# The order of sixteen units at the head of a three-stage kernel: tile by tile in place of interleaved

### Which function is being tuned?

```python
f = lower_bound + (1 - lower_bound) * sigmoid(f_logit)
h = f[:, t] * h + (1 - f[:, t]) * x[:, t]      # for each token t; y[:, t] = h
x = y.reshape(6080, 256)
h = x @ w_in;  x = maximum(0.01 * h, h) @ w_out          # first MLP
h = x @ w_in2; return where(h > 0, h, exp(minimum(h, 0)) - 1) @ w_out2
```

### What was edited?

The units go in the order (0, 0) ... (0, 7), (1, 0) ... (1, 7). Before, they went (0, 0) to (0, 3), then (1, 0), (0, 4), (1, 1), (0, 5), (1, 2), (0, 6), (1, 3), (0, 7), then (1, 4) to (1, 7). With it the loads of weight blocks are put in another order on the queue, the splits of `w_in1` and `w_out1` blocks go one per unit, and the splits of the first five blocks of sums go to units 10 to 14, one per unit (before: to units 6, 8, 10, 12 and 14).

```diff
-    LEAD = 4
     def unit(i):
-        if i < LEAD:
-            return 0, i
-        if i >= UNITS - LEAD:
-            return 1, i - H
-        p = (i - LEAD) // 2
-        return (0, p + LEAD) if (i - LEAD) % 2 else (1, p)
+        return divmod(i, H)
@@ loads
             load_a(4)
+            load_w_out(4)
             load_a(5)
             load_scan(1)
-            load_w_out(4)
+            load_w_out(5)
             load_a(6)
-            load_w_out(5)
             load_w_out(6)
-            load_w_in(0)
             load_a(7)
             load_w_out(7)
+            load_w_in(0)
@@ ScalarE, unit_extra
                 if i == 1:
                     first_split(2)
-                    split_a(3)
-                    split_w_out(1)
                 if i == 2:
                     first_split(3)
-                    split_w_out(2)
-                if i == 3:
-                    split_w_out(3)
-                if i >= 3 and i % 2 and (i + 5) // 2 < H:
-                    split_a((i + 5) // 2)
-                if i >= 4 and i % 2 == 0 and i // 2 + 2 < H:
-                    split_w_out(i // 2 + 2)
+                if 1 <= i < H - 2:
+                    split_a(i + 2)
+                if 1 <= i < H:
+                    split_w_out(i)
@@ ScalarE's loop over units, and VectorE's unit_after
-                if 6 <= i and i % 2 == 0:
-                    split_w_in((i - 6) // 2)
+                if H + 2 <= i < UNITS - 1:
+                    split_w_in(i - H - 2)
@@ VectorE, unit_extra
-                if i >= 3 and i % 2 and (i + 5) // 2 < H:
-                    split_a((i + 5) // 2)
-                if i >= 4 and i % 2 == 0 and i // 2 + 2 < H:
-                    split_w_out(i // 2 + 2)
+                if 2 <= i < H - 2:
+                    split_a(i + 2)
@@ VectorE, unit_after
-                if i < LEAD:
+                if i < H:
                     split_w_out(i)
```

### What did one profiled run look like?

How to read it: one execution, slowest core, us unless ns; L and a number is a source line. 1 busy time by engine, 2 the same in 40 slices (tenths; PEclk the granted TensorE clock), 3 DMA queues, 4 the chain that set the end, 5 groups by cost and what they waited for, 6 DMA issues and landing times.

```text
span 1005.5 us, 12388 instructions
## 1 busy us (share of the span) xinstructions
PE 996.9 (99%) x4365; PEld 819.7 (82%) x4365; DVE 815.4 (81%) x1062; ACT 618.3 (61%) x953; POOL 45.1 (4%) x69
## 2 busy tenths in 40 slices
PE   8999999999999999999999999999999999999998
PEld 5888888888788888888878888888888888888886
DVE  7574888788788788788889888888888888888785
ACT  8654645545544644556676666766676767666664
POOL 0132110000000000012210000000000000000000
PEclk9999999999999999999999999999999999999999
DMA  5402100200300300103130110010011011001001
GB/s 187 159 29 104 63 1 19 106 1 0 125 1 1 121 5 1 63 11 104 43 115 1 35 49 1 1 58 25 1 42 42 1 43 41 1 1 42 1 1 42
DMA packets 18174, 42.41 MB, mean 42 GB/s; under 512 B 1728, under 2 KB 8896, under 8 KB 18112
## 3 DMA queue, kind: packets, MB, share of 16 engines
q1 hardware_dynamic: 17968, 41.62, 11.9%
q10 hardware_dynamic: 144, 0.00, 0.0%
HBM read 29.16 MB, written 12.45 MB: 41 GB/s over the span
## 4 chain that ended last, share of the span: by engine, by line
PE 96%; DVE 3%; ACT 1%; issue 0%; DMA 0%; DVEq 0%; ACTq 0%
PE y_ps L1059 17%; PE y_ps L1060 17%; PE y_ps L1061 17%; PE a_ps L1051 8%; PE a_ps L1052 8%; PE a_ps L1050 8%; PE c_ps L1050 4%; PE c_ps L1051 4%; PE c_ps L1052 4%; PE b_ps L1051 2%; PE b_ps L1052 2%; PE b_ps L1050 2%; PE a_ps L1108 1%; PE a_ps L1107 1%; PE a_ps L1109 1%; DVE g_lo L857 0%
## 5 line engine op out<-in xcount | busy, mean ns | idle before, releaser
L1059 PE MATMUL y_ps<-g_hi,w_out_hi 128*128 128x506 f32 (+1 forms) x760 | 296.8, 391 | 1.9 <-DVE w_out_lo L724 1.1
L1060 PE MATMUL y_ps<-g_lo,w_out_hi 128*128 128x506 f32 (+1 forms) x760 | 296.1, 390 | 0.0
L1061 PE MATMUL y_ps<-g_hi,w_out_lo 128*128 128x506 f32 (+1 forms) x760 | 296.1, 390 | 0.0
L1059 PEld LDWEIGHTS y_ps<-g_hi,w_out_hi 128*128 128x128 f32 x760 | 143.2, 188 | 35.0 <-DVE g_lo L857 2.3
L1061 PEld LDWEIGHTS y_ps<-g_hi,w_out_lo 128*128 128x128 f32 x760 | 143.2, 188 | 29.6
L1060 PEld LDWEIGHTS y_ps<-g_lo,w_out_hi 128*128 128x128 f32 x760 | 143.3, 188 | 29.1
L529 ACT CAST g_hi<-e 128x1012 fp32r<-128x1012 f32 (+1 forms) x87 | 91.1, 1047 | 101.0 <-DVE e L843 99.9
L1052 PE MATMUL a_ps<-x_hi,w_in_lo 128*128 128x506 f32 (+1 forms) x352 | 137.2, 390 | 0.0
L1051 PE MATMUL a_ps<-x_lo,w_in_hi 128*128 128x506 f32 (+1 forms) x352 | 137.2, 390 | 0.0
L1050 PE MATMUL a_ps<-x_hi,w_in_hi 128*128 128x506 f32 (+1 forms) x352 | 137.0, 389 | 0.0
L857 DVE TENSOR_TENSOR g_lo<-e,g_hi 128x1012 fp32r<-128x1012 f32 (+1 forms) x87 | 105.4, 1212 | 6.7 <-ACT g_hi L529 1.8
(11 more groups left out here) (144 smaller groups left out, 1471.7 us busy)
## 6 DMA issues: line engine op xcount, KB each, us to landing
w_in_raw<-w_in SPq DMA_DIRECT2D x16, 256.0 KB, 3.0
mid<-result SPq DMA_DIRECT2D x8, 506.0 KB, 3.4
x_in<-mid SPq DMA_DIRECT2D x4, 1012.0 KB, 5.2
outT<-result SPq DMA_DIRECT2D x8, 506.0 KB, 3.3
f_in<-f_logitT SPq DMA_DIRECT2D x6, 506.0 KB, 4.7
x_in<-xT SPq DMA_DIRECT2D x6, 506.0 KB, 5.5
c<-w_in SPq DMA_DIRECT2D x8, 256.0 KB, 5.2
result<-w_out SPq DMA_DIRECT2D x8, 256.0 KB, 6.0
```

Of the source, the lines that this page charges most:

```text
L1059: nc.tensor.matmul(out, w_out_hi[:, p, at], hi, start=(p == 0 and j == 0), stop=False)
L1060: nc.tensor.matmul(out, w_out_hi[:, p, at], lo, start=False, stop=False)
L1061: last = nc.tensor.matmul(out, w_out_lo[:, p, at], hi, start=False, stop=(p == H - 1 and j == 1))
```

### How long did it take before?

| quantity | value |
|---|---|
| time, median of 3 | 1007.24 us |
| profiled execution: time, span | 1007.28 us, 1005.5 us |
| PE (matmul) busy | 996.9 us, 99% of the span, 4365 matmuls |
| DVE / ACT / POOL busy | 815.4 us / 618.3 us / 45.1 us |
| granted TensorE clock | 0.999 |
| chain that ended last | PE 96%, DVE 3%, ACT 1% |
| ACT copy of 128x506, mean | 583 ns |
| ACT cast of 128x1012, mean | 1047 ns |
| DMA between 30 and 35 us | 309 GB/s, 0.96 of the engines' time |
| DMA between 40 and 45 us | 0 GB/s |

### Faster or slower?

The edit hardly moved the run time (+0.42%).

The changed kernel takes 1011.27 us (median of 4, 1010.68 to 1013.13) against 1007.15 us (median of 4, 1006.64 to 1007.84): 4.12 us more, ratio 1.0042 with a 95% interval of 1.003 to 1.0054. It is slower, clear of noise.

A forecast was written before the change was run, and what follows sets the result against it. The prediction took TensorE to bound the kernel where the change acts. It summed 1007.2 + 1.6 (late load at unit 4) + 2.2 (ring of w_in blocks) = 1011.0 us, range 1008.2 to 1013.4.

The forecast's parts named there:

- the ring: Single buffer of w_in blocks, units 10 to 14: 7.4 us a turn against 5.44 a unit, about 2.2 us lost near 97.
- the late load: At unit 4's down products: VectorE's split comes 2.1 us later against 0.42 us slack, a stall of about 1.6 us.
- Nothing to win: TensorE's matmuls already run back to back and their number stays the same; chance of faster 0.03.
- The strongest way to the other side: Loads land early enough for unit 4, GpSimd takes 2.4 us a turn: 1007.4 us; chance of within 0.2% was 0.22.
- The two losses: TensorE's stalls at unit 4, about 1.6 us, and near 97 us, about 2.2 us, summed onto 1007.2 us.

### Why was the prediction right?

The forecast was 1011.0 us (1008.2 to 1013.4), slower with 0.75; measured 1011.27. The main cause is the ring of one buffer for the blocks of `w_in1` from which GpSimd forms sums: with one split per unit in place of one per two units, a turn of load, sums and splits (6.0 to 7.6 us) is longer than a unit (5.44 us), ScalarE, which works in order, stands behind it, and TensorE loses 2.8 us at 95 to 102 us. A second buffer for these blocks alone brought 1011.27 us down to 1008.42 us, and the new placement of the splits alone, in the kernel before, made the same three pauses (2.85 us). The smaller cause is a late load at 42 us, worth 1.05 to 1.3 us by the medians.

The mechanisms were right; that the sum came within 0.3 us is partly luck. It had 1.6 us for the late load and 2.2 for the ring; by the medians they are 1.05 to 1.3 and 2.85 to 3.1 us, so one term was too large and the other too small.

- *Nothing to win, since TensorE is already packed.* Right. It made as many matmuls in as much busy time, and with both waits taken away the changed order took 1007.14 us against 1007.10 us before.
- *The ring loses about 2.2 us, for its fourth turn ends near 98.9 us and TensorE wants the banks near 97.* Right in mechanism, sized 0.6 us low. A turn was taken as 7.4 us, with 3.4 us for GpSimd in each; GpSimd took 3.5, 2.3, 3.2 and 1.8 us, and the mean turn was 6.9 us. TensorE came for the banks earlier than was said, too: in the kernel before the matmul that needs them started at 95.67 us. With the new placement alone the fourth turn ended at 96.84 us, so both ends of the sum lay late, by 2.1 and 1.3 us, and their difference came out near by luck. The changed kernel's 99.1 us beside the forecast 98.9 is luck as well: its ring started 2.4 us late, behind the pause at 42 us. The forecast speaks of the last four blocks of `w_in`; the change moves the splits of the first five, and the four turns are those of blocks 1 to 4, which changes no number. What was left out is one stop: TensorE stopped three times, for the split of the last unit but one (0.5 us), for the banks of the last unit (0.9) and for the copy behind it (1.35), and the sum had only the last two in it, together at 2.2 us.
- *A late load loses about 1.6 us at unit 4*, since VectorE's split for it comes 2.1 us later against a slack of 0.42 us. Right place, and about the right size (2.0 us in the profiled execution, about 1.35 in that of the kernel with the second buffer, 1.05 to 1.3 by the medians), but by two errors that cancel in part. With the 0.38 us of a later start of the whole execution taken off, the split ended 1.6 us later and not 2.1: the scan's load went out 0.60 us later (forecast 0.69) and one more copy on ScalarE cost 0.54 (0.58), but the further transfer ahead delayed the load that ScalarE waits for by only 0.36 us (0.8). And one operation was missed: unit 4 is now the fifth unit of tile 0 and uses block 4 of `w_out1`, whose low part VectorE makes only behind the unit's own split (0.68 us), where before it used block 0, long done. TensorE waited for that one.
- *The strongest way to the other side*, loads in time and GpSimd at 2.4 us a turn: with the load of block 6 of `w_in1` put ahead of the scan's inputs alone the load was in time, and the kernel still took 1010.22 us. GpSimd did come near its part (2.3 and 1.8 us) in two turns of four. That was not enough, because the other two took 3.5 and 3.2 us, and the transfer (2.7 us) and the two splits (about 1.35) come on top in every turn.
- *The two losses add.* Right. With that load put ahead alone the kernel kept its late pauses at nearly the same lengths, at 1010.22 us; with the second buffer alone it took 1008.42 us; with both 1007.14 us. Over the time of before these are 3.1, 1.3 and 0.0 us, and 3.1 + 1.3 = 4.4 stands beside the measured 4.1.

### What carries over to other kernels?

When work is moved closer together, compare the turn of each single-buffered ring (load, transform, consume, free) with the new period of its consumer: here the longer ring cost TensorE nothing for three turns, until the slack of the pipeline was used up, and then it stopped every engine that waits for it in order. Ask of each unit in a new order what it uses for the first time, and what stands ahead of that in the lists of the engines and of the load queue. A second buffer took the transfer, 2.7 us of each turn, out of the ring here; half of it was memory that is idle only at that time.

### What did the runs show of the hardware?

- GpSimd's subtraction and addition of 128x128 took 0.46 us when VectorE was idle, and mostly 0.90 or 1.43 us when it began while VectorE ran. In the changed kernel one such operation took 1.43 us from 75.91 us while VectorE ran from 75.55 to 77.02 us, and VectorE's own operation grew from 1.21 to 1.47 us; in the kernel with the second buffer, where GpSimd's work fell into VectorE's pause from 70.7 to 72.6 us, all four took 0.46 us. The Trainium skill, "SBUF — State Buffer", section "Who interferes with whom", says that a VectorE instruction with two SBUF inputs contends with a GpSimd instruction that reads SBUF. The trace agrees: VectorE's subtractions have two such inputs, and both sides took longer. The forecast had it only in that one long turn of GpSimd's was taken for all.
- In one profiled execution with three short pauses (0.26, 0.65 and 1.07 us; the kernel before with the splits moved) TensorE's granted clock fell to 0.50, its 1.2 GHz level, behind the third pause, for 1.6 us of loss. Three pauses of nearly the same lengths in the changed kernel and in that with the earlier load left the clock at 1.00 and the matmuls 0.23 us apart. The slowest run of the changed kernel (1013.13 us) has the same mean clock, 0.997, as that execution, so the drop may not belong to one kernel. What made the difference stays open.
- In the profiled execution of the kernel before, matmuls between 360 and 420 us came 1% slower than in the changed kernel (263 against 266 in 60 us) at a granted clock of 1.00 in both; the cause is not known. Such a drift, about 1.4 us over that execution, is as large as the smaller of the two losses, so the losses were read from the starts of the matmuls where they happen, and not from the spans.
